# Attention with routed experts: the last piece's transposes and copies put in another order, and TensorE's chunk loop written out

### What does this kernel compute?

```python
mag = sqrt(a_re**2 + a_im**2); scale = minimum(mag, 0.999) / (mag + 1e-6)
ar, ai = a_re * scale, a_im * scale
for t in range(768):                       # per batch and head
    S_re, S_im = ar[t]*S_re - ai[t]*S_im + outer(k[t], v[t]), ar[t]*S_im + ai[t]*S_re
    y[t] = q[t] @ S_re
...
x = y by rows; x = moe(x); out = leaky(x @ w_in) @ w_out
```

### What does the change do?

Four things are changed in `attention`.

- `scale_kq` signals the scaled queries of a piece on a semaphore of their own, and TensorE's transposes of the queries wait for that one, those of the keys as before for the scaled keys.
- ScalarE's loop over the pieces is two turns shorter. After it come, in this order: all eight copies of piece 14, the squares and reciprocals of piece 15, the copies of piece 15's queries, the copy of the chunk ends, and the copies of piece 15's keys. Before, the squares and reciprocals of piece 15 came first, then the copies of pieces 14 and 15, then the chunk ends.
- Piece 15's staged copies go to rows of the tile `a` that are used up, without waiting for the store of piece 14. The chunk ends are transposed into a fifth PSUM bank, between the transposes of piece 15's queries and keys.
- TensorE's loop over the two halves becomes a Python loop, so the instructions of both passes are written out. The loops of the other engines stay as they are.

```diff
@@ -94,6 +94,8 @@
     xo = x_place[:CHUNK].rearrange("p (b n) -> p b n", b=BG)
 
     staged = [t[:D2].rearrange("p (c h l) -> p c h l", c=NC, h=NH) for t in (x_place, mem("k_staged", NC * NH * PIECE))]
+
+    staged_last = [A_place[:D2, (3 + i) * W:(3 + i) * W + NC * NH * PIECE].rearrange("p (c h l) -> p c h l", c=NC, h=NH) for i in (0, 2)]
     landed = [t.rearrange("p (a s h l) -> p a s h l", a=2, s=NP, h=NH)
               for t in (A_place[:D2, 0:2 * NH * CHUNK], temps[:D2, 2 * NH * D:2 * NH * D + 2 * NH * CHUNK])]
     epsilon = mem("epsilon", 1)
@@ -105,6 +107,7 @@
     causal = mem("causal", CHUNK)[:CHUNK]
 
     psT = psum[0:4]
+    psE = psum[4][:D2]
     psA = [psum[n][:CHUNK, 0:QUAD * CHUNK].rearrange("p (h t) -> p h t", h=QUAD) for n in (0, 1)]
     psK = [psum[n][:CHUNK, 0:QUAD * D2].rearrange("p (h d) -> p h d", h=QUAD) for n in (2, 3)]
     HB = NH // 2
@@ -128,6 +131,7 @@
     s_csq = sem("cumulative_squared")
     s_norm = sem("norm_ready")
     s_nrec = sem("norm_recip_ready")
+    s_qs = sem("q_scaled_ready")
     s_kq = sem("kq_scaled")
     s_ends = sem("ends_ready")
     s_tr = sem("transposed")
@@ -146,6 +150,7 @@
     s_sw = sem("swapped_ready")
     s_st = sem("state_ready")
     s_xs = sem("x_stored")
+    s_endsT = sem("ends_transposed")
     s_staged = sem("second_half_stored")
     s_back = [sem("second_half_back_even"), sem("second_half_back_odd")]
     s_placed = sem("second_half_placed")
@@ -220,7 +225,7 @@
 
             def store(s):
                 sp.wait_ge(s_ev, 2 * NB * (s + 1))
-                for back, tile in zip((q_back, k_back), staged):
+                for back, tile in zip((q_back, k_back), staged if s < NP - 1 else staged_last):
                     sp.dma_start(back[s], tile.rearrange("p c h l -> p (c h l)")).then_inc(s_staged, 16)
 
             def fetch(t):
@@ -292,8 +297,8 @@
                 act.wait_ge(s_act, steps(1))
                 nc.scalar.activation(w0, w0, ACT.Exp, scale=-1.0).then_inc(s_nrec, 1)
 
-            def copy_transposes(s):
-                for j in range(2 * NB):
+            def copy_transposes(s, banks=range(2 * NB)):
+                for j in banks:
                     n = 2 * NB * s + j
                     act.wait_ge(s_tr, n + 1 + START)
                     l0 = j % 2 * TPB
@@ -302,9 +307,9 @@
                         out = (QTn if j < NB else KTn)[:, :, s * PIECE + l0:s * PIECE + l0 + TPB]
                         nc.scalar.copy(out, src.rearrange("p (l n) -> p n l", l=TPB)).then_inc(s_ev, 1)
                         continue
-                    if s:
+                    if 0 < s < NP - 1:
                         act.wait_ge(s_staged, 32 * s)
-                    out = staged[j // NB][:, :, :, l0:l0 + TPB]
+                    out = (staged if s < NP - 1 else staged_last)[j // NB][:, :, :, l0:l0 + TPB]
                     nc.scalar.copy(out, src.rearrange("p (l h c) -> p c h l", l=TPB, c=NC)).then_inc(s_ev, 1)
 
             def place(t):
@@ -319,8 +324,8 @@
             roots(0)
             minus_imaginary(0)
             squares(1)
-            for s in range(NP + 2):
-                if 1 <= s <= NP:
+            for s in range(NP):
+                if s >= 1:
                     cum_squares(s - 1)
                     norm_recip(s - 1)
                 if s + 1 < NP:
@@ -331,9 +336,13 @@
                     copy_transposes(s - 2)
                 if s + 1 < NP:
                     minus_imaginary(s + 1)
-            n = 2 * NB * NP
-            act.wait_ge(s_tr, n + 1 + START)
-            nc.scalar.copy(ET.rearrange("p g c h k -> p (g c h k)"), psT[n % 4][:D2, 0:GROUPS * 2 * P]).then_inc(s_ET, 1)
+            copy_transposes(NP - 2)
+            cum_squares(NP - 1)
+            norm_recip(NP - 1)
+            copy_transposes(NP - 1, range(NB))
+            act.wait_ge(s_endsT, 1)
+            nc.scalar.copy(ET.rearrange("p g c h k -> p (g c h k)"), psE[:, 0:GROUPS * 2 * P]).then_inc(s_ET, 1)
+            copy_transposes(NP - 1, range(NB, 2 * NB))
 
             for g in range(GROUPS):
                 for t in range(NC):
@@ -404,7 +413,7 @@
                     dve.wait_ge(s_kqload[s % 2], 32 * (s // 2 + 1))
                     if s >= 2:
                         dve.wait_ge(s_tr, 2 * NB * (s - 1) + START)
-                    nc.vector.tensor_tensor(qs[:, s % 2].rearrange("p l c d -> p c l d"), now, qq, ALU.mult)
+                    nc.vector.tensor_tensor(qs[:, s % 2].rearrange("p l c d -> p c l d"), now, qq, ALU.mult).then_inc(s_qs, 1)
                     return
                 if n == 1:
                     dve.wait_ge(s_nrec, s + 1)
@@ -532,9 +541,18 @@
             pe.sem_inc(s_y, START)
             pe.wait_ge(s_const, 3)
             for s in range(NP):
-                pe.wait_ge(s_kq, s + 1 + START)
                 for j in range(2 * NB):
                     n = 2 * NB * s + j
+                    if j == 0:
+                        pe.wait_ge(s_qs, s + 1)
+                    elif j == NB:
+                        if s == NP - 1:
+                            pe.wait_ge(s_ends, 1)
+                            for i in range(2 * GROUPS):
+                                ins = nc.tensor.transpose(psE[:, i * P:(i + 1) * P],
+                                                          ends[:, i // 2, i % 2].rearrange("p j d -> p (j d)"), ident)
+                            ins.then_inc(s_endsT, 1)
+                        pe.wait_ge(s_kq, s + 1 + START)
                     if n >= 4:
                         pe.wait_ge(s_ev, n - 3)
                     tile = (qs if j < NB else ks)[:, s % 2]
@@ -542,16 +560,9 @@
                         ins = nc.tensor.transpose(psT[n % 4][:D2, i * P:(i + 1) * P],
                                                   tile[:, (j % NB) * TPB + i].rearrange("p c d -> p (c d)"), ident)
                     ins.then_inc(s_tr, 1)
-            n = 2 * NB * NP
-            pe.wait_ge(s_ends, 1)
-            pe.wait_ge(s_ev, n - 3)
-            for i in range(2 * GROUPS):
-                ins = nc.tensor.transpose(psT[n % 4][:D2, i * P:(i + 1) * P],
-                                          ends[:, i // 2, i % 2].rearrange("p j d -> p (j d)"), ident)
-            ins.then_inc(s_tr, 1)
-            pe.wait_ge(s_ev, n)
+            pe.wait_ge(s_ev, 2 * NB * NP)
             pe.wait_ge(s_ET, 1)
-            with pe.Fori(0, GROUPS) as g:
+            for g in range(GROUPS):
                 for t in range(NC):
                     for j in range(NQ):
```

### What did one profiled run look like?

How to read it: one execution, slowest core, us unless ns; L and a number is a source line. 1 busy time by engine, 2 the same in 40 slices (tenths; PEclk the granted TensorE clock), 3 DMA queues, 4 the chain that set the end, 5 groups by cost and what they waited for, 6 DMA issues and landing times. The chain is left out here.

```text
span 1095.0 us, 15191 instructions
## 1 busy us (share of the span) xinstructions
PE 864.6 (79%) x5628; PEld 762.1 (70%) x5628; DVE 602.2 (55%) x1009; ACT 507.5 (46%) x875; POOL 69.2 (6%) x94
## 2 busy tenths in 40 slices
PE   0233233369998999691999994999999999999998
PEld 0122233359998999541999994788888888888887
DVE  4999999974554555217767774353333333333332
ACT  5788888864443333032555553343232323233222
POOL 1000000000000000000232322000000000000000
PEclk9966666669999999895899998899999999999999
DMA  3234444326676111282966632100001010000000
GB/s 108 87 129 130 130 129 131 108 87 132 144 141 130 45 45 45 76 319 54 333 228 219 217 106 75 41 1 31 28 1 58 1 58 1 1 29 1 30 1 29
DMA packets 79913, 100.10 MB, mean 91 GB/s; under 512 B 32322, under 2 KB 68442, under 8 KB 79584
## 3 DMA queue, kind: packets, MB, share of 16 engines
q1 hardware_dynamic: 72800, 83.58, 25.4%
q0 software_dynamic: 3712, 10.81, 3.5%
q10 hardware_dynamic: 3328, 4.72, 1.5%
HBM read 77.62 MB, written 22.35 MB: 91 GB/s over the span
## 5 line engine op out<-in xcount | busy, mean ns | idle before, releaser
L1487 PE MATMUL banks<-dense_xT,w_even 128*128 128x512 f32 x864 | 215.2, 394 | 1.4 <-DVE dense_xT L1386 1.4
L1500 PE MATMUL banks<-dense_hT,w_out_split 128*128 128x512 f32 x864 | 211.7, 389 | 0.0
L542 PE MATMUL banks<-attention 128*96 128x128 f32 x384 | 79.1, 396 | 167.2 <-ACT attention L303 127.2
L1409 DVE TENSOR_TENSOR leaky<-low,banks 128x512 f32<-128x512 f32 x96 | 66.0, 688 | 256.8 <-ACT low L1449 256.8
L542 PEld LDWEIGHTS banks<-attention 128*96 128x96 f32 x384 | 69.3, 188 | 176.8 <-ACT attention L303 132.0
L1487 PEld LDWEIGHTS banks<-dense_xT,w_even 128*128 128x128 f32 x864 | 162.5, 190 | 35.4 <-DVE dense_xT L1386 1.8
L1500 PEld LDWEIGHTS banks<-dense_hT,w_out_split 128*128 128x128 f32 x864 | 162.0, 188 | 34.6 <-DVE dense_hT L1412 0.8
L1449 ACT ACTIVATE low<-banks 128x512 f32<-128x512 f32 x96 | 57.4, 598 | 272.0 <-PE banks L1487 272.0
L594 PE MATMUL banks<-attention 96*96 96x96 f32 x512 | 85.9, 249 | 0.0
L596 PE MATMUL banks<-attention 96*96 96x96 f32 x512 | 85.2, 248 | 0.0
L1412 DVE TENSOR_TENSOR dense_hT<-leaky,dense_hT 128x512 fp32r<-128x512 f32 x96 | 65.8, 685 | 0.1
(11 more groups left out here) (182 smaller groups left out, 1385.7 us busy)
## 6 DMA issues: line engine op xcount, KB each, us to landing
w_raw_even<-in_moe_w SPq DMA_DIRECT2D x8, 1536.0 KB, 6.9
w_raw_odd<-in_moe_w SPq DMA_DIRECT2D x8, 1536.0 KB, 9.6
attention<-in_a_re SPq DMA_DIRECT2D x16, 288.0 KB, 3.2
attention<-in_a_im SPq DMA_DIRECT2D x16, 288.0 KB, 3.8
attention<-in_v POOLq DMA_DIRECT2D x16, 288.0 KB, 6.6
attention<-in_k SPq DMA_DIRECT2D x16, 288.0 KB, 4.8
attention<-in_q SPq DMA_DIRECT2D x16, 288.0 KB, 5.2
q_back<-attention SPq DMA_DIRECT2D x16, 288.0 KB, 4.0
```

Source lines behind the costliest of these rows:

```text
L542: ins = nc.tensor.transpose(psT[n % 4][:D2, i * P:(i + 1) * P], tile[:, (j % NB) * TPB + i].rearrange("p c d -> p (c d)"), ident)
L1409: nc.vector.tensor_tensor(act_h[:, g % 3], low[:, g % 3], psH[g % 3], ALU.max).then_inc(s_act, 1)
L1487: ins = nc.tensor.matmul(psH[g % 3], W_in[:, a, k, f * P:(f + 1) * P], xT[:, n % 2, b, k], start=(k == 0 and (a, b) == SPLIT[0]), stop=(k ...
L1500: ins = nc.tensor.matmul(psO[m], W_out[:, a, f, m * P:(m + 1) * P], hT[:, g % HR, b], start=(f == 0 and (a, b) == SPLIT[0]), stop=(f == KF ...
```

### What were the times without the change?

| | |
|---|---|
| measured time, median of 3 | 1096.87 us (1096.35 to 1097.07) |
| profiled execution: own time / span | 1096.58 us / 1095.0 us |
| TensorE matmul busy | 864.6 us (79%) |
| VectorE busy | 602.2 us (55%) |
| ScalarE busy | 507.5 us (46%) |
| phase one on VectorE, until 218 us | 201.82 us busy of 218.00 |
| TensorE in phase two, 248 to 336 us | 87.59 us busy of 88.00, granted clock 1.00 |
| TensorE from 218 to 248 us | 18.44 us busy of 30.00, granted clock 0.63 |

### What happened to the run time?

Change in run time: -0.68%.

| | before | after |
|---|---|---|
| time, median (lowest to highest) of 10 executions each | 1097.30 us (1096.35 to 1101.06) | 1092.19 us (1089.80 to 1095.08) |
| profiled execution: own time / span | 1096.58 / 1095.0 us | 1092.32 / 1090.7 us |

The ratio is 0.9932 (95% interval 0.9916 to 0.9948). On 1096.87 us that is 7.5 us (5.7 to 9.2), which would be 1089.4 us. The prediction was 1093.0 us with a range from 1090.8 to 1095.6: the direction was right, the predicted gain too small, by more than the range allowed. The medians in the table are only 5.1 us apart: they take in the first three executions of each kernel, and the other seven average 1098.60 and 1091.19 us, whose ratio is 0.9932. Executions of the kernel before spread over several microseconds, and both the median of its first three (1096.87) and the profiled one lie near their lower end.

A forecast was written before the change was run, and what follows sets the result against it. A chain through the attention (VectorE's last piece, its copying, TensorE's two passes), then router, experts and dense, sets the end. Gains 0.4 + 2.2 + 1.3 = 3.9 us give 1093.0 us, range 1090.8 to 1095.6.

The forecast's parts named there:

- The pause: Between TensorE's two attention passes: the 2.16 us wait, taken for the loop's jump, goes, gaining 2.2 us.
- The slow stretch: Just behind the pause: eight products take 1.49 us, not 0.84; if this 3.8 us slowness leaves, some 1.3 us gained.
- The part before the passes: End of phase one: keys come near 244.5, passes start about 248.0 instead of 248.41, gaining 0.4 us.
- The step that the new order gives back about 3 of the 3 to 4 us that were to be had: Before the passes: next-to-last piece's copies ahead of the last squaring delay the keys, leaving 0.4 us of 3 to 4.
- The strongest way to the other side: Store lands 3 us later, delaying keys equally; written-out code pauses like the jump; time near 1099.5 us; slower: chance 0.04.

### Why the gain was larger than predicted

The main cause of the gain is the hardware loop on TensorE, as the prediction had it. The loop's jump back takes 3460 ns, of which 2.16 us show as a pause between the two passes, and in the profile that the prediction read the granted clock fell to 0.56 for 3.9 us behind the pause. With the passes written out and nothing else changed the kernel ran at 0.9958 of its time (0.9939 to 0.9977), 4.6 us, and the attention's two passes took 201.7 us in place of 205.8. With all of the change except this, the ratio was 0.9990 (0.9974 to 1.0007).

The step that failed is the sum: 0.4 us before the passes, 2.2 for the pause and 1.3 for the slow stretch, 3.9 us in all, read from one execution. The first and the last term were too small. At the attention's last store one pair of profiles shows 5.4 us, a second pair 7.0 (455.21 against 448.22).

- **The pause, predicted at 2.2 us: right.** In the profile after, the second pass begins without a gap, and the branch at the loop's line filled the time in the profile before.
- **The slow stretch, predicted at 1.3 us and as a consequence of the pause: right in kind, undersized.** The row that the prediction read, eight products in 1.49 us in place of 0.84, makes 1.7 us out of its 3.8 us of slowness, and not 1.3. The second pass became 1.74 us shorter. A pause of 2.87 us put between the written-out passes by a semaphore brought the slow stretch back and cost 1.8 us besides its own length. What the prediction put at nothing is a fall of the clock elsewhere: in a second profile of the kernel before it fell at the start of the first pass, and that pass took 2.8 us longer, while the second one ran at full speed behind a pause of 2.06 us. So the slow stretch does not follow every pause. In the four profiles with the passes written out and no pause put in, no such fall was seen in the passes; that the writing out prevents the fall in the first pass is not shown.
- **The part before the passes, predicted at 0.4 us: undersized, 1.34 us in the first pair and 1.78 in the second.** The prediction held that the next-to-last piece's copies, put ahead of the last squaring, wait for a store and so delay the squaring and the scaled keys. This order of events was right: ScalarE waited for the store until 234.13 (predicted near 234.3), and the keys came 7.2 us behind the squaring. But six copies took 2.5 us and not 3 (the squaring started at 236.62, predicted at 237.3), and from the keys to the first score it took 3.2 us, in the second pair 2.8, and not 3.5. Some 0.3 to 0.4 us of the gain here are the way into the loop, for which the prediction had no term: from the end of the last copy to the first score it took 0.45 and 0.48 us in the two profiles of the kernel before, 0.34 with the loop put back into the changed kernel, and 0.05 to 0.10 in the five profiles without the loop.
- **The step that the new order gives back about 3 of the 3 to 4 us that were to be had: wrong.** With the last squares put back ahead of the copies the keys came 2.8 us earlier, and the passes started only 1.0 us earlier (245.49 in place of 246.51). ScalarE then copies from 236.99 to 245.43 with hardly a break, so the copies set the start. The 245.49 is 2.9 us ahead of the kernel before; 0.3 of that is an earlier course of phase one in that execution and 0.4 the way into the loop. Only some 2.2 us were thus to be had from the copies, and the order cost 1.0 of them.
- **The strongest way to the other side did not happen.** It held that the store lands 3 us late and the written-out code pauses. The store landed in time, and the code did not pause.
- **The starting point lay low.** The 1096.58 us of the profile that the prediction read, and the 1096.87 us that it counted from, lie some 2 us under the medians of later executions of the kernel before (1098.50 and 1098.34). In the first pair 0.9 us came on top before the passes, 0.4 from the slow stretch, and 0.2 in the first pass, which goes with the pause: to its last product that pass took 100.72 to 100.76 us in three profiles with a pause behind it, and 100.50 to 100.56 up to the second pass's start in the four without one.

How much of the measured 7.5 us (5.7 to 9.2) is the clock's fall at varying places is not settled: there are two profiles of the kernel before, with one fall in each. That the clock matters for the spread is seen in the times: of 26 executions of the kernel before on one chip, the twelve with a mean granted clock of 0.905 or more have a median of 1097.0 us, and the eight at 0.900 or less one of 1100.8. These times do not show which stage it fell in. The stages behind the attention add a spread of their own, 639.9 to 643.2 us from the last store to the end over eight profiles, with no order by kernel.

### What carries over to other kernels?

Look at the boundary of a hardware loop in the timeline of the engine that bounds the kernel: here a loop of only two turns cost some 0.4 us on the way in, 2.1 us of pause between its turns and, in the profile read first, 1.7 us of lowered clock behind the pause, and with both turns written out none of the three was seen. Before an engine's queue is reordered, add up its own work between the two points: a result that arrived 2.8 us earlier was worth 1.0 us, since the copies of another engine filled the time. Where the clock's falls differ from one execution to the next, one profile can show too little or too much of their cost, and the spread of the measured times belongs in the range.

### What did the runs show of the hardware that was not expected?

- The branch of the loop on TensorE's sequencer took 3460 ns when it jumped back and 83 ns when it left the loop; in a second profile of the same kernel 3360 and 83, and with the loop put back into the changed kernel 3305 and 82. The way into the loop took 0.3 to 0.4 us more than the same code written out. What the sequencer did in that time is not shown.
- The fall of TensorE's clock behind a pause is not the same in each execution. Behind 2.16, 2.00 and 2.87 us of pause the clock went to about half for 3 to 4 us, within some 1 us of the restart. In a second profile of the kernel before it stayed at 1.00 behind a pause of 2.06 us, but went to 0.51 for 6.5 us at the start of the first pass, where TensorE had stood idle 2.02 us ahead of its last transposes and 1.42 us ahead of the first score.
